# Attention weights in the body transposed in 32x32 blocks by VectorE and placed by transfers through DRAM

## What was changed

In the body (not in the lead) a step's normalised weights, 128 rows of 384 columns, are transposed by one VectorE instruction in 32x32 blocks into `blocks`. A transfer writes `blocks` to a DRAM scratch, and four transfers, one for each group of 32 partitions, read it back into `pT` with the blocks at their places, in runs of 32 elements. TensorE waits for these four before it attends. The weights of first steps are written with a gap so that one read pattern serves all. Outside the body, the transposes of the combine weights in the tail move ahead of the loop that they stood in, and get five PSUM banks where they had three.

```diff
+            blocks = [sb(f"blocks{i}", [P, 3 * P]) for i in range(2)]
...
-        TRANS_AT = [8, 12, 25, 29, 43, 47]
+        TRANS_AT = [6, 9, 23, 26, 41, 44]
+        OUT_BLOCKS_AT = [7, 10, 24, 27, 42, 45]
+        IN_BLOCKS_AT = [10, 13, 27, 30, 45, 48]
         BODY_END = NQ * len(PIECES)
         ATTEND_AT = [17, 17, 35, 35, BODY_END, BODY_END]
...
+            def blocks_out(p, n, a):
+
+                sp.wait_ge(s_tp, FROM + place(n, a) + 1)
+                sp.nop(nofuse=True)
+                sp.wait_ge(s_pT[a % 2], FROM + 64 * moved(n, a))
+                sp.nop(nofuse=True)
+                sp.dma_start(scratch[a % 2], blocks[a % 2][:, :]).then_inc(s_scr[a % 2], 16)
+
+            def blocks_in(p, n, a):
+
+                sp.wait_ge(s_scr[a % 2], FROM + 16 * moved(n, a) + 16)
+                sp.nop(nofuse=True)
+                sp.wait_ge(s_pv, FROM + place(n, a) - 1)
+                sp.nop(nofuse=True)
+                moves = scratch[a % 2].rearrange("(c k) (b g q) -> g k b c q", c=4, b=3, g=4)
+                for g in range(4):
+                    sp.dma_start(pT[a % 2][32 * g:32 * g + 32, :, :].rearrange("k b (c q) -> k b c q", c=4),
+                                 moves[g]).then_inc(s_pT[a % 2], 16)
...
@@ SyncE, expert(): after the loads of unit u
+                    for k in range(len(PIECES)):
+                        t = len(PIECES) * u + k
+                        for s_ in body_steps(p, e, last, OUT_BLOCKS_AT, t):
+                            blocks_out(*s_)
+                        for s_ in body_steps(p, e, last, IN_BLOCKS_AT, t):
+                            blocks_in(*s_)
...
@@ ScalarE: pT_copy and its calls are gone
-            def pT_copy(p, n, a, lead):
...
@@ VectorE
+            def block_transposes(p, n, a):
+
+                dve.wait_ge(s_norm, FROM + place(n, a) + 1)
+                dve.wait_ge(s_scr[a % 2], FROM + 16 * moved(n, a))
+                dve.transpose(blocks[a % 2][:, :], pr_of(n, a, False).rearrange("p h k -> p (h k)")).then_inc(s_tp, 1)
...
                         for s_ in body_steps(p, e, last, TRANS_AT, t):
-                            if s_[2] % 2 == 1:
-                                pT_copy(*s_, False)
+                            block_transposes(*s_)
...
@@ TensorE
             def attend_pair(steps):
                 for p, n, a in steps:
-                    copied(n, a, False)
+                    pe.wait_ge(s_pT[a % 2], FROM + 64 * moved(n, a) + 64)
+                    if a % 2 == 0:
+                        pe.wait_ge(s_oc, FROM + place(n, a))
...
-                        for s_ in body_steps(p, e, last, TRANS_AT, t):
-                            transposes(*s_, False)
...
@@ TensorE, tail
+            pe.wait_ge(s_chi, 2)
+            pe.wait_ge(s_clo, 1)
+            combine_transposes(0)
             for c in range(2):
                 pe.wait_ge(s_h2, c + 1)
...
+            for g in range(1, 5):
+                combine_transposes(g)
             pe.wait_ge(s_htc, 2)
             for n in range(8, 16):
                 _, r, k = GROUPS[n]
                 pe.wait_ge(s_ws[n], 32 if group_slot(n) is slot_logit else 16)
-                if n == 9:
-                    pe.wait_ge(s_chi, 2)
-                    pe.wait_ge(s_clo, 1)
-                if 9 <= n < 14:
-                    combine_transposes(n - 9)
```

More of the change, by code:

```diff
@@ L14, with build @@
 P = 128
-def build(nc, q_t, k_t, v_n, probs, w1, w2, phi, m2w1, m2w2, out):
+def build(nc, q_t, k_t, v_n, probs, w1, w2, phi, m2w1, m2w2, scratch, out):
     NPAIR, _, DH, S = q_t.shape
@@ L241, in build @@
         s_tp = sem("s_tp")
-        s_ta = sem("s_ta")
+        s_pT = [sem(f"s_pT{i}") for i in range(2)]
+        s_scr = [sem(f"s_scr{i}") for i in range(2)]
         s_td = sem("s_td")
@@ L322, in build @@
         FILL = {0: 4, 1: 4, 2: 4, 3: 4, 4: 4, 5: 4}
-        DVE_MORE = (LEAD + 1) // 2
         def step(s):
@@ L394, in score_banks, with transposed, weights_of, moved @@
             return banks[:, 3:5, BAND * (a % 2):BAND * (a % 2) + BAND]
[L396 to L401, removed]
+        def transposed(a):
+            both = bank[2 + a % 2].rearrange("p (h q) -> p h q", h=4)
+            return both[:, 0:3:2, :], both[:, 1, :]
+        def weights_of(p, n, a, lead):
+            buf = pr_of(n, a, lead).rearrange("p h k -> p (h k)")
+            if is_first(p, a):
+                return buf.rearrange("p (b k) -> p b k", b=3)[:, 0:3:2, :]
+            return buf.rearrange("p (h k) -> p h k", h=2)
+        def moved(n, a):
+            return ATT // 2 * n + a // 2 - LEAD // 2
         def pair_tokens(p, n, a):
@@ L519, in build @@
         ps_sp, ps_st, ps_dt = bank[3], bank[4], bank[1]
-        ps_ct = (bank[7], bank[0], bank[2])
+        ps_ct = (bank[7], bank[0], bank[2], bank[5], bank[6])
         ps_e1, ps_ht, ps_e2 = (bank[5], bank[6]), (bank[3], bank[4]), bank[1]
@@ L539, in _ @@
         def _(sp):
+            for s_x in s_pT + s_scr:
+                sp.sem_inc(s_x, FROM)
             def qk_load(p, n, w):
@@ L619, in attention_loads @@
                 qk_load(p, n, 1)
+            def blocks_out(p, n, a):
[13 more added lines that the diff above has]
+                                 moves[g]).then_inc(s_pT[a % 2], 16)
             def region_free():
-                sp.wait_ge(s_td, PASSES * KD * (ATT // 2) + DVE_MORE)
+                sp.wait_ge(s_td, LEAD)
                 sp.wait_ge(s_pv, FROM + PASSES * STEPS)
@@ L721, in norm @@
                 w = width(p, a)
-                buf = pr_of(n, a, lead)
                 pool.wait_ge(s_rinv, place(n, a) + 1)
-                pool.tensor_tensor(buf[:, :, 0:w], buf[:, :, 0:w],
+                buf = weights_of(p, n, a, lead)
+                pool.tensor_tensor(buf, buf,
                                    rinv[:, a, :].unsqueeze(2).broadcast_to([P, 2, w]),
@@ L860, in _ @@
         def _(act):
-            for s_x in (s_exp, s_oc, s_rplus, s_ta):
+            for s_x in (s_exp, s_oc, s_rplus):
                 act.sem_inc(s_x, FROM)
@@ L869, in exps @@
                 for h in range(2):
-                    ins = act.activation(buf[:, h, 0:w], neg_s[a % 2][:, h, 0:w], ACT.Exp,
+                    ins = act.activation(buf[:, h, :], neg_s[a % 2][:, h, 0:w], ACT.Exp,
                                          bias=negmax[:, a, h:h + 1], scale=-1.0,
@@ L977, in expert @@
                                 pair_copy(*s_)
-                        for s_ in body_steps(p, e, last, TRANS_AT, t):
-                            if s_[2] % 2 == 0:
-                                pT_copy(*s_, False)
                         for s_ in body_steps(p, e, last, EXP_AT, t):
@@ L1057, in cT_copy @@
                 act.activation(cT[:, 4 * g:4 * g + n, :],
-                               ps_ct[g % 3][:, 0:n * P].rearrange("p (t c) -> p t c", t=n),
+                               ps_ct[g][:, 0:n * P].rearrange("p (t c) -> p t c", t=n),
                                ACT.Copy).then_inc(s_cta, 1)
@@ L1148, in inverse, with pT_copy @@
                 dve.reciprocal(rinv[:, steps, :], rsum[:, steps, :]).then_inc(s_rinv, two_steps(n, a, lead))
-            def pT_copy(p, n, a, lead):
+            def pT_copy(p, n, a):
                 dve.wait_ge(s_tp, FROM + place(n, a) + 1)
                 dve.wait_ge(s_pv, FROM + place(n, a) - 1)
-                if lead and not is_first(p, a):
+                if not is_first(p, a):
                     dve.tensor_copy(pT[a % 2][:, :, :],
                                     bank[2 + a % 2][:, 0:3 * P].rearrange("p (h q) -> p h q", h=3)).then_inc(s_td, 1)
[L1156 to L1161, removed]
+                else:
+                    dve.tensor_copy(pT[a % 2][:, 0:3:2, :], transposed(a)[0]).then_inc(s_td, 1)
+            def block_transposes(p, n, a):
+                dve.wait_ge(s_norm, FROM + place(n, a) + 1)
+                dve.wait_ge(s_scr[a % 2], FROM + 16 * moved(n, a))
+                dve.transpose(blocks[a % 2][:, :], pr_of(n, a, False).rearrange("p h k -> p (h k)")).then_inc(s_tp, 1)
             def x_rest(p, n):
@@ L1248, in _ @@
                 if 0 <= j < LEAD:
-                    pT_copy(*step(j), True)
+                    pT_copy(*step(j))
                 j = v + LEAD_I
@@ L1408, in scores, with copied, transposes @@
                 ins.then_inc(s_sc, 1)
-            def copied(n, a, lead):
+            def copied(n, a):
                 if a < 0:
                     n, a = n - 1, a + ATT
-                if isinstance(n, int) and n < 0:
-                    return
-                if lead:
+                if n >= 0:
                     pe.wait_ge(s_td, place(n, a) + 1)
[L1418 to L1423, removed]
-                pe.wait_ge(s_norm, FROM + place(n, a) + 1)
[L1425 to L1429, removed]
+            def transposes(p, n, a):
+                pe.wait_ge(s_norm, FROM + place(n, a) + 1)
+                copied(n, a - 2)
+                front, rest = transposed(a)
```

(17 more changed lines are left out.)

## The computation

```python
# q, k, v: (4, 8, 576, 64); window 128; row-wise softmax over the band
scores = scale * (q @ k^T)
scores = where((rel >= 0) & (rel < 128), scores + slopes * (-abs(rel)), -1e9)
attn = exp(scores - max); attn = attn / (sum(attn) + 1e-9)
x = (attn @ v)                                   # -> (2304, 512)
# first mixture: 4 experts, w1 (512, 1024), w2 (1024, 512)
p = probs / (probs.sum(-1) + 1e-9)
x = sum_e p[:, e] * (relu(x @ w1[e]) @ w2[e])
# second mixture: 8 experts with 4 slots each
logits = x @ phi
slot_in = softmax(logits, axis=0).T @ x
slot_out[e] = relu(slot_in[e] @ w1_2[e]) @ w2_2[e]
out = softmax(logits, axis=1) @ slot_out
```

## The kernel as it stood

| | |
|---|---|
| time, median of 3 runs | 958.58 us (957.15 to 959.55) |
| time of the profiled execution | 958.94 us, span 957.2 us |
| TensorE matmul busy | 932.4 us (97%) |
| VectorE busy | 563.7 us (59%) |
| ScalarE busy | 455.3 us (48%) |
| GpSimd busy | 626.2 us (65%) |
| DMA packets, bytes | 88979, 117.69 MB |
| mean granted TensorE clock | 0.993 of full |

### One profiled run, no edit

How to read it: one execution, slowest core, us unless ns; L and a number is a source line. 1 busy time by engine, 2 the same in 40 slices (tenths; PEclk the granted TensorE clock), 3 DMA queues, 4 the chain that set the end, 5 groups by cost and what they waited for, 6 DMA issues and landing times.

```text
span 957.2 us, 18462 instructions
## 1 busy us (share of the span) xinstructions
PE 932.4 (97%) x6003; PEld 783.5 (82%) x6003; DVE 563.7 (59%) x1111; ACT 455.3 (48%) x1024; POOL 626.2 (65%) x560
## 2 busy tenths in 40 slices
PE   8899999999999999999999999999999999999995
PEld 5577888888888888888888888989898989897532
DVE  5756665565565675665665655766555565655602
ACT  6754544554554674554554454654344444433312
POOL 5867667766769886667667679896666666651000
PEclk9999999999999999999999999999999999999998
DMA  9914224224233233232242221223232424147896
GB/s 288 262 38 142 69 64 142 68 71 134 68 88 119 70 100 108 70 115 91 68 126 79 69 88 45 88 67 121 79 129 68 131 66 134 44 153 282 336 399 236
DMA packets 88979, 117.69 MB, mean 123 GB/s; under 512 B 7264, under 2 KB 59488, under 8 KB 88928
## 3 DMA queue, kind: packets, MB, share of 16 engines
q1 hardware_dynamic: 88928, 117.04, 37.8%
HBM read 112.30 MB, written 4.72 MB: 122 GB/s over the span
## 4 chain that ended last, share of the span: by engine, by line
PE 86%; POOL 5%; issue 3%; SPq 2%; DVE 2%; ACT 1%; DMA 1%; DVEq 0%; POOLq 0%; ACTq 0%
PE banks L1563 40%; PE banks L1544 34%; PE banks L1725 2%; PE banks L1404 1%; PE banks L1698 1%; PE banks L1454 1%; PE banks L1467 1%; PE banks L1434 1%; POOL pr L724 1%; PE banks L1622 1%; POOL xt L785 1%; DMA k_a<-k_t 1%; POOL ws_lo L755 1%; PE banks L1738 1%; POOL h_lo L775 0%
## 5 line engine op out<-in xcount | busy, mean ns | idle before, releaser
L1215 DVE SCALAR_TENSOR_TENSOR acc<-banks,prob,acc 128x512 f32<-128x512 f32 x288 | 215.4, 748 | 201.3 <-PE banks L1563 200.5
L1563 PE MATMUL banks<-w_hi,h_hi 128*128 128x512 f32 x576 | 228.6, 397 | 0.2 <-POOL h_lo L775 0.2
L1563 PE MATMUL banks<-w_hi,h_lo 128*128 128x512 f32 x576 | 228.4, 396 | 0.0
L1563 PE MATMUL banks<-w_lo,h_hi 128*128 128x512 f32 x576 | 227.2, 394 | 0.0
L775 POOL TENSOR_TENSOR h_lo<-c,h_hi 128x384 fp32r<-128x384 f32 x141 | 150.8, 1085 | 103.9 <-ACT c L967 103.8
L755 POOL TENSOR_TENSOR ws_lo<-w_sum,ws_hi 128x1024 fp32r<-128x1024 f32 x47 | 115.6, 2459 | 64.2 <-ACT ws_hi L941 64.2
L965 ACT ACTIVATE h_hi<-c 128x384 fp32r<-128x384 f32 x141 | 73.3, 520 | 151.0 <-PE banks L1563 82.7
L1544 PE MATMUL banks<-xT_hi,ws_hi 128*128 128x384 f32 x376 | 126.1, 335 | 1.8 <-DVE u L1202 1.3
L1563 PEld LDWEIGHTS banks<-w_hi,h_lo 128*128 128x128 f32 x576 | 107.9, 187 | 23.3
L1544 PE MATMUL banks<-xT_lo,ws_hi 128*128 128x384 f32 x376 | 126.5, 336 | 0.0
L1544 PE MATMUL banks<-xT_hi,ws_lo 128*128 128x384 f32 x376 | 125.9, 335 | 0.0
(11 more groups left out here) (195 smaller groups left out, 1542.2 us busy)
## 6 DMA issues: line engine op xcount, KB each, us to landing
w_raw<-w SPq DMA_DIRECT2D x96, 512.0 KB, 4.1
slot_w<-m2w SPq DMA_DIRECT2D x4, 2048.0 KB, 11.9
early<-m2w SPq DMA_DIRECT2D x12, 512.0 KB, 5.7
early<-m2w SPq DMA_DIRECT2D x3, 2048.0 KB, 12.2
v_a<-v_n SPq DMA_DIRECT2D x20, 256.0 KB, 5.4
v_b<-v_n SPq DMA_DIRECT2D x20, 256.0 KB, 4.7
q_a<-q_t SPq DMA_DIRECT2D x10, 288.0 KB, 4.5
k_a<-k_t SPq DMA_DIRECT2D x10, 288.0 KB, 5.3
```

Source lines behind the costliest of these rows:

```text
L1215: dve.scalar_tensor_tensor(acc[:, tile, :], ps_y[tt % 2][:, :], prob[:, tile, bass.ds(e, 1)], acc[:, tile, :], ALU.mult, ALU.add).then_inc ...
L1563: ins = pe.matmul(ps_y[tt % 2][:, :], hh[:, f, tt * P:(tt + 1) * P], wp[u % 2][:, f, :], start=m == 0, stop=m == 3 * FT - 1)
```

## Forecast, written ahead of the run

The prediction took TensorE to bound the body: 959 - 13 (transposes removed) + 20 (first pairs' waits) + 7 (second and third pairs) = 973 us. It predicted 972 us, 80% range 945 to 994.

## Timing with the edit

The edit cost 3.1% of the run time.

The changed kernel takes 989.06 us (985.23 to 989.68, 4 runs), the kernel before in the same comparison 958.24 us: ratio 1.0314, 95% interval 1.0292 to 1.0336. That is 31 us slower, where 14 were forecast, and inside the forecast range, 5 us under its upper end. The span of the profiled execution is 987.4 us, before 957.2.

A forecast was written before the change was run, and what follows sets the result against it.

The forecast's parts named there:

- TensorE bounds the body: In the body TensorE sets the time, busy for all 220 us from 110 to 330 us at full clock.
- taking the transposes off it: On TensorE in the body, 44 steps' transposes removed: about 0.3 us a step, 13 us gained in all.
- The second read of the first pair: In SyncE's program behind unit 1's two weight loads: TensorE waits 1.6 to 3.5 us, eight times, 13 to 28 us.
- the forecast's own landing at 414.5 to 416: First pair's second read lands then; its pieces last from 408.59 to 412.93.
- the expert matmuls: On TensorE in the body: claimed to be four fifths of the chain of waits.
- the third pairs: Seven in the body, with 9 to 11 us for their transfers: given 0.5 us of waiting each.
- its own packets: On the weights' queue: 96 packets an engine take 2 to 4 us, so a landing not before 4 us.
- the second and third pairs, seven of each: In the body, 9 to 11 us available for their transfers: 0.5 us of waiting each, 7 us in all.
- the forecast's sum of 973: Whole kernel: 959 - 13 + 20 + 7 = 973 us.
- the start: Time of the kernel before, from which the forecast's sum begins: 959 us.

## Looking back

### Why the prediction was wrong

**The main cause.** The change costs 31 us because TensorE, which had no idle time in the body, now waits 33.7 us for attention weights whose transfers SyncE issues late or right behind large loads, and runs at half clock behind some of those waits. It is not the transfers as such: with one entry of the reads' schedule moved by one piece and four `v` loads issued eight pieces earlier, all transfers unchanged, the kernel took 948.5 us, against 989.1 as changed and 956.8 for the kernel before on that chip. (A pair is two steps that TensorE attends together; the body has 22 of them, eight first, seven second and seven third pairs of an expert.)

**What was right.** TensorE bounds the body, and taking the transposes off it was forecast to give 13 us: with the products reading a constant tile and waiting for nothing, the last product with `v` came 13.0 us sooner, and the kernel took 945.1 us. The second read of the first pair was forecast to stand in SyncE's program behind the two weight loads of unit 1 and to cost 13 to 28 us, 20 in the sum: it cost 20.9. (From the forecast's own landing at 414.5 to 416 the range is 13 to 25 us, since 416 is 3.1 us behind the need and not 3.5. And the expert matmuls are 74% of the whole chain before, three quarters and not four fifths. Neither enters the sum.) Moving that read alone ahead of the loads took the kernel to 962.3 us. That the third pairs might cost 3.5 us was a little pessimistic: they cost nothing.

**Right for a partly wrong reason.** The forecast made the first pair's read late by its own packets, 96 on each DMA engine at 20 to 40 ns, and let it land no sooner than 4 us. The added packets took 16 ns each in the mean, about 1.6 us a step, and a read landed after 2.4 us in the median. Two other things took the time. Each of four reads a step occupies SyncE for 0.62 us, 2.5 us a step, which was not in the sum. And the last read, right behind 1 MB of weights, landed 3.2 to 4.4 us after its issue; over the eight pairs that is 11 us more than at 2.4 us each, so by this estimate about half of the 20.9 us. That these came to the forecast's 20 us is luck: errors of like size cancelled. With the reads cut in two, the same packets in twice the instructions, the kernel took 1112.5 us; with one read a step, of 1536-byte rows that leave the blocks unplaced, 952.9 us. The Trainium skill, DMA: Bandwidth & Descriptors, section "Issuing engines are not separate DMA queues", calls the sequencer's time to start a DMA usually small relative to the DMA itself. Here it isn't: 2.5 us of issue stand beside 2.4 us from an issue to its landing. The section "Anatomy of one DMA" of that page puts the fixed cost of a transfer that GpSimd issues at about 2 us. These are issued by SyncE, and the trace shows a like size for fixed cost and movement together: medians of 1.9 us for the write of 192 KB and 2.4 us for a read of 48 KB.

**The step that failed.** The forecast held that the second and third pairs, seven of each, have 9 to 11 us for their transfers, and gave them 0.5 us of waiting each. The second pairs cost 1.8 us each, 12.8 us in all, where 3.5 were in the sum. The forecast counted how long the pieces last and not what SyncE has to do in that time: at the turn of unit 2 two weight loads, four `v` loads (2.4 us), a write that lands 3.9 to 5.6 us after its issue behind their bytes, where 1.9 is usual, and eight reads (5.2 us), in one program, in order. The `v` loads moved alone took these waits to 0.9 us and the kernel to 971.6 us.

**The term that was missing.** The idle time was counted at its length and no more. But the clock fell to half six times in the body, 27.3 us in all, always at one of these waits. The sum of the profiled executions: up to the last attend the changed kernel is 31.1 us later; -13.0 us for the transposes and +33.7 us of waits leave 10.4 us, which I put down to the clock. A second reading agrees: from the first to the last pair of the body, less the waits, the changed kernel needed 493.2 us, and three kernels with the same transposes off TensorE and no half clock there 481.9 to 482.6 (one that reads a constant tile, and two whose reads take whole rows, four or one a step). Filling the waits with 2.4 us of idle work on TensorE removed every such stretch and the kernel took 983.8 us, 5 us less though it had more to do. The Trainium skill, TensorE: Matmul & The Clock Gate, section "What's actually happening", states that the clock is halved when TensorE has been idle; by this rule a wait costs more than its length, and the trace agrees, at 10 us on 33.7, though not for every wait.

**The sum as measured.** 958.2 - 13.0 + 20.9 + 12.8 + 10.4 = 989.3 us, beside 989.1 measured. It closes by construction, since the 10.4 us are what was left over; with the second reading, 10.8, it comes to 989.7. Of the 16 us by which the forecast's sum of 973 was short, 9.3 are the second pairs, 10.4 the clock, 0.9 the first pairs, -3.5 the third pairs, and -0.8 the start, 958.2 and not 959.

**What stays open.** Why an issue takes 0.62 us for 32 partitions in 384 runs, 0.61 us for 16 partitions in 192 runs, 0.42 us for 32 whole rows, and 0.32 us for 128 whole rows, was not settled; it goes neither with bytes nor with packets. Nor why one wait of 1.8 us lowers the clock and another of 2.9 us does not; in the kernel with four reads of whole rows a step, 19.6 us of waits of up to 2.4 us each lowered it not at all. Whether another engine's queue would take the reads off SyncE's program was not tried.

### What to carry to other kernels

When a change gives an engine's work to transfers, write out the issuing engine's program for the stretch: its order, each issue's time, and which wait holds the rest back. Here its order decided between 989 and 948 us with the same transfers. A transfer that depends on another needs work for the issuing engine between the two, and a small one that is waited for should not be issued right behind large ones. On a saturated TensorE, give the clock a term of its own: here waits of 33.7 us, the longest 3.8, cost about a third on top, and waits of 19.6 us, the longest 2.4, nothing.

### What the runs showed of the hardware

The issue of one transfer held SyncE for 0.32 to 0.62 us depending on its form, not on its bytes (192 KB in 0.32 us, 48 KB in 0.62 us). Packets of 128 bytes took 13 ns each in the median, against 65 ns for the mean packet of the kernel before, 1.3 KB. VectorE's transpose of 128x384 float32 in 32x32 blocks took 0.57 us. Half of the full clock appeared in six stretches, 27.3 us in all, at TensorE waits of 1.8 to 3.8 us, but at only six of the fifteen. A write of 192 KB that lands after 1.9 us in the median needed 5.2 us behind 288 KB of `v` and two weight tiles, and a read of 48 KB that lands after 2.4 us needed 3.2 to 4.4 us right behind two weight tiles.
